# Eight first tiles as straight code with gathered first rows, and the up projection on both halves at once

### Which function is being tuned?

```python
# attention: q, k, v (2, 8, 576, 64), s (2, 8, 576)
cum = np.cumsum(np.maximum(s, 0.0), axis=-1)
scores = scale * q @ k.T + np.minimum(-(cum[:, :, :, None] - cum[:, :, None, :]), 0.0)   # causal
x = softmax(scores) @ v                       # as (1152, 512)

# layer 1: w_gate (512, 8), w1 (8, 512, 1024), w2 (8, 1024, 512)
logits = x @ w_gate
expert_idx = np.argmax(logits, axis=1)        # gate_w: softmax of the chosen one
for e in range(8):
    mask = expert_idx == e
    out[mask] = gate_w[mask, None] * (np.maximum(x[mask] @ w1[e], 0.0) @ w2[e])

# layer 2: domain_probs (1152, 4), w1 (4, 512, 1024), w2 (4, 1024, 512)
p = domain_probs / (domain_probs.sum(-1, keepdims=True) + 1e-09)
for e in range(4):
    out += p[:, e:e + 1] * (np.maximum(x @ w1[e], 0.0) @ w2[e])
```

### Which lines change?

The order of the experts' first tiles and the form of the up product change; attention and the dense layer stay as they are.

- The rows of `x` are also stored in token order (`x_dram`). VectorE marks which token stands in each of the first 192 slots, TensorE turns the marks into token numbers, and two indirect DMAs gather those rows into `x_first` for expert 0. The ten scattering DMAs are issued after these two.
- The first tile of each of the eight experts is straight code. Experts with more than 192 tokens have the rest done ahead of these, in code that all engines jump over when no expert has more.
- In the up product one matmul sends both parts of `x` (384 columns) through the high weights, and one sends the high part (192 columns) through the low weights. The right half of the PSUM bank is copied to SBUF by ScalarE (`h1_right`) and added to the left half in place by VectorE, before ScalarE's ReLU and VectorE's low part.
- The sum over heads of the logits is made in part ahead of the last heads, and the warming matmuls ahead of the first tile are 16 and 8 in place of 80.

```diff
         def up_bank(ft):
-            return bank[ft % UP_BANKS][:, 0:TOK]
+            return bank[ft % UP_BANKS][:, 0:2 * TOK]
 
...
+        def any_more(eng):
+
+            eng.wait_ge(m["most_ready"], 1)
+            most = eng.value_load(most_of[0:1, 0:1], min_val=0, max_val=N)
+            return eng.If(most > TOK)
...
+            def store_x(b_, i0, i1):
+
+                rows = slice(b_ * S + START[i0], b_ * S + START[i1 - 1] + ROWS[i1 - 1])
+                sp.dma_start(x_dram[rows, :].rearrange("(i p) d -> p i d", p=ROWS[i0]),
+                             x_nat[0:ROWS[i0], b_ * NT + i0:b_ * NT + i1, 0:DM]).then_inc(m["x_stored"], 16)
+
+            sp.wait_ge(m["norm_done"], 2 * PAIR_UNITS)
+            store_x(0, 0, 1)
+            store_x(0, 1, NT)
+            W1S, W2S = (0, 1, 2, 3), (4, 5, 6, 7)
             stream(1, 1, W1S)
-            sp.wait_ge(m["route_ready"], 3)
+            for i in range(NT):
+                sp.wait_ge(m["norm_done"], 3 * PAIR_UNITS + NT + (i + 1))
+                store_x(1, i, i + 1)
...
+            with any_more(sp):
...
+                                load_rows(more_start(end, j), "more_x_rows_loaded")
...
+            stream(1, 1, W2S[:2])
             sp.wait_ge(m["scattered"], 16 * RT)
             sp.wait_ge(m["slots_zeroed"], 16)
-
...
+            load_rows(expert_value(sp, off_of, 1, 0, N), "x_rows_loaded")
             sp.dma_start(pay[:, :, :], x_slots[0:N, DM:XROW].rearrange("(t p) c -> p t c", p=P)).then_inc(m["p2_loaded"], 16)
...
-                            load_tile(tile_start(own, j))
-                    load_tile(offset_of(nxt))
-
-            with sp.Fori(0, E1 - 2) as e:
-                expert(e, e + 1, (e + 1, e + 1, False), (e + 2, e + 2, False))
-            expert(E1 - 2, E1 - 1, (E1 - 1, E1 - 1, False), (E1, 0, True))
-            expert(E1 - 1, 0, (E1, 0, True), (E1 + 1, 1, True))
+            stream(1, 1, W2S[2:])
+            stream(2, 2, W1S)
+            for e in range(1, E1):
+                if e < E1 - 1:
+                    sp.wait_ge(m["xT_psum"], (e + 1) * 2)
+                    load_rows(expert_value(sp, off_of, e + 1, 0, N), "x_rows_loaded")
+                n1, n2 = e + 1, e + 2
+                stream(n1, n1 % E1, W2S, n1 >= E1)
+                stream(n2, n2 % E1, W1S, n2 >= E1)
...
+            pool.wait_ge(m["x_stored"], 16 * (2 + NT))
+            pool.wait_ge(m["first_id_ready"], 1)
+            for g_ in range(TURNS):
+                pool.indirect_dma_start(x_first[:, g_, :], None, x_dram[:, :],
+                                        bass.IndirectOffsetOnAxis(first_id[0:ROWS_T, g_:g_ + 1], 0)).then_inc(m["first_loaded"], 16)
             pool.wait_ge(m["payload_in"], 16 * 2 * B)
             pool.wait_ge(m["route_ready"], 1)
             for r in range(RT):
...
+                split_lo_last(e + 1, (e + 1) % 2, DVE_PIECES)
...
-            def tile(col, split=None):
-
-                t = act.snap(T, min_val=0, max_val=E1 + MAXT)
+            def h1_high(t, ft, more):
+                act.wait_ge(m[more + "h1_sum"], t * KF + (ft + 1))
+                sc.activation(h1T[:, ft % (LAG + 1), 0, :], up_bank(ft)[:, 0:TOK], ACT.Relu).then_inc(m[more + "h1_hi"], 1)
+
+            def tile(t, col, more="", last=False, split=None):
+
                 for ft in range(KF):
-                    act.wait_ge(m["h1_psum"], t * KF + (ft + 1))
-                    sc.activation(h1T[:, ft % (LAG + 1), 0, :], up_bank(ft), ACT.Relu).then_inc(m["h1_hi"], 1)
-                    if split is not None and ft < KF - 1:
-                        split_hi(*split, ft)
-                x_hi(t + 1)
+                    act.wait_ge(m[more + "h1_psum"], t * KF + (ft + 1))
+                    if more:
+                        alone(act)
+                    sc.activation(h1_right[:, ft % 2, :], up_bank(ft)[:, TOK:2 * TOK], ACT.Copy).then_inc(m[more + "h1_right"], 1)
+                    if ft > 0:
+                        h1_high(t, ft - 1, more)
+                    if split is not None and ft > 0:
+                        split_hi(*split, ft - 1)
+                h1_high(t, KF - 1, more)
+                if not last:
+                    x_hi(t + 1)
                 if split is not None:
                     split_hi(*split, KF - 1)
...
+                                tile(t, more_start(end, j), "more_", True)
+                                act.reg_add(T, T, 1)
+                        alone(act)
+                    alone(act)
+                alone(act)
+
...
+            def partial_logits():
+
+                dve.wait_ge(m["norm_done"], 3 * PAIR_UNITS + NT)
+                ve.tensor_reduce(r_["lg"][:, 0:NT, :], by_expert(0, 0, H), AX.X, ALU.add).then_inc(m["partial_logits"], 1)
+                ve.tensor_reduce(head_logits[:, NT:RT, H * E1:LOGITS], by_expert(NT, 0, H - 2), AX.X,
+                                 ALU.add).then_inc(m["partial_logits"], 1)
 
...
-            then(ve.tensor_reduce(r_["lg"][:, :, :], head_logits[:, :, :].rearrange("p r (h e) -> p r e h", h=H), AX.X, ALU.add))
+            dve.wait_ge(m["partial_logits"], 2)
+            then(ve.tensor_reduce(r_["lg"][:, NT:RT, :], by_expert(NT, H - 2, H + 1), AX.X, ALU.add))
...
             then(ve.tensor_tensor(r_["eq"][:, :, :], lg, over_e(mx), ALU.is_equal))
-            then(ve.tensor_tensor(r_["sh"][:, :, :], lg, over_e(mx), ALU.subtract))
 
             then(ve.tensor_tensor(r_["val"][:, :, :], r_["eq"][:, :, :], descending[:, :, :], ALU.mult))
             then(ve.tensor_reduce(c_["mv"][:, :], r_["val"][:, :, :], AX.X, ALU.max))
             then(ve.tensor_tensor(r_["one"][:, :, :], r_["val"][:, :, :], over_e(c_["mv"][:, :]), ALU.is_equal))
-            for b_ in range(B):
-                then(ve.memset(r_["one"][64:P, b_ * NT, :], 0.0))
-            then(ve.tensor_copy(onehot[:, :, :], r_["one"][:, :, :]))
-            then(ve.tensor_reduce(e_["cnt"][:, :], r_["one"][:, :, :].rearrange("p r e -> p e r"), AX.X, ALU.add))
-            ve.tensor_copy(oh_sum[:, :], e_["cnt"][:, :]).then_inc(m["onehot_ready"], 1)
+            dve.wait_ge(m["sums_cleared"], 4 + B)
+            ve.tensor_tensor(onehot[:, :, :], r_["one"][:, :, :], valid[:, :, :], ALU.mult).then_inc(m["onehot_ready"], 1)
+            ve.tensor_tensor(r_["sh"][:, :, :], lg, over_e(mx), ALU.subtract).then_inc(m["shift_ready"], 1)
+            dve.wait_ge(m["onehot_ready"], 1)
+            then(ve.tensor_reduce(e_["cnt"][:, :], onehot[:, :, :].rearrange("p r e -> p e r"), AX.X, ALU.add))
+            ve.tensor_copy(oh_sum[:, :], e_["cnt"][:, :]).then_inc(m["counted"], 1)
+            dve.wait_ge(m["rank_ready"], 1)
+            rank = bank[2][:, 0:RT * E1].rearrange("p (r e) -> p r e", r=RT)
+            then(ve.scalar_tensor_tensor(out=first_slot[:, :], in0=rank[:, :, 0], scalar=1.0, in1=onehot[:, :, 0],
+                                         op0=ALU.add, op1=ALU.mult))
+            for r in range(RT):
+                ve.tensor_scalar(in_first[:, r, :], slot_row[:, :], first_slot[:, r:r + 1], None,
+                                 ALU.is_equal).then_inc(m["first_ready"], 1)
...
-            rank = bank[2][:, 0:RT * E1].rearrange("p (r e) -> p r e", r=RT)
-            then(ve.tensor_copy(e_["all"][:, :], bank[2][:, 256:256 + E1]))
+            dve.wait_ge(m["token_psum"], 1)
+            ve.tensor_reduce(first_token[0:ROWS_T, :], half[3][0:ROWS_T, 0:2 * TURNS].rearrange("p (g v) -> p g v", v=2), AX.X,
+                             ALU.add).then_inc(m["first_step"], 1)
+            dve.wait_ge(m["first_step"], 1)
+            ve.tensor_copy(first_id[0:ROWS_T, :], first_token[0:ROWS_T, :]).then_inc(m["first_id_ready"], 1)
...
-            def tile(col, split=None):
-
-                t = dve.snap(T, min_val=0, max_val=E1 + MAXT)
+            def h1_low(t, ft, more):
+                dve.wait_ge(m[more + "h1_hi"], t * KF + (ft + 1))
+                ve.scalar_tensor_tensor(out=h1T[:, ft % (LAG + 1), 1, :], in0=up_bank(ft)[:, 0:TOK], scalar=0.0,
+                                        in1=h1T[:, ft % (LAG + 1), 0, :].bitcast(F32), op0=ALU.max,
+                                        op1=ALU.subtract).then_inc(m[more + "h1_lo"], 1)
+
+            def tile(t, col, more="", last=False, split=None):
+
                 for ft in range(KF):
-                    dve.wait_ge(m["h1_hi"], t * KF + (ft + 1))
-                    ve.scalar_tensor_tensor(out=h1T[:, ft % (LAG + 1), 1, :], in0=up_bank(ft), scalar=0.0,
-                                            in1=h1T[:, ft % (LAG + 1), 0, :].bitcast(F32), op0=ALU.max,
-                                            op1=ALU.subtract).then_inc(m["h1_lo"], 1)
-                    if split is not None and ft > 0 and (ft - 1) % 4 < 3:
+                    dve.wait_ge(m[more + "h1_right"], t * KF + (ft + 1))
+                    if more:
+                        alone(dve)
+                    ve.tensor_tensor(up_bank(ft)[:, 0:TOK], up_bank(ft)[:, 0:TOK], h1_right[:, ft % 2, :],
```

(153 more changed lines are left out.)

206 lines of the change are left out of this document (124 added, 82 removed).

### What does the profiler show before the change?

One profiled execution on the slowest core, in us unless ns is written; L12 is line 12 of the kernel. 1 busy time (PEld: TensorE's weight loads), 2 busy tenths in 40 slices (PEclk: granted clock), 3 DMA queues, 4 the chain that ended last, 5 costly groups with the idle time before them and its releaser, 6 DMA issues.

```text
span 765.4 us, 13990 instructions
## 1 busy us (share of the span) xinstructions
PE 726.6 (95%) x4788; PEld 658.1 (86%) x4789; DVE 318.8 (42%) x820; ACT 264.0 (34%) x632; POOL 159.8 (21%) x174
## 2 busy tenths in 40 slices
PE   6989998789889999998999999999999999999996
PEld 5777777579889999997999989999998999989995
DVE  4787777505446666665331223312144121212211
ACT  3777777205435565653311113211133111111110
POOL 4666667131212222221110001100011000001101
PEclk9899999899889999999999999999999999999999
DMA  7735513145545766664420003300021000001001
GB/s 188 217 90 160 163 24 114 47 150 167 159 160 192 229 218 219 220 219 133 133 77 0 1 1 114 106 0 0 0 82 27 0 0 0 0 0 41 14 27 41
DMA packets 56053, 71.45 MB, mean 93 GB/s; under 512 B 33968, under 2 KB 33968, under 8 KB 55504
## 3 DMA queue, kind: packets, MB, share of 16 engines
q1 hardware_dynamic: 54384, 65.01, 28.0%
q0 software_dynamic: 1456, 4.76, 1.7%
q10 hardware_dynamic: 176, 1.22, 0.5%
HBM read 65.78 MB, written 5.19 MB: 93 GB/s over the span
## 4 chain that ended last, share of the span: by engine, by line
PE 84%; issue 8%; POOL 3%; SPq 1%; DVE 1%; DMA 1%; ACT 0%; DVEq 0%; POOLq 0%; ACTq 0%
PE bank L1143 27%; PE wide L1154 26%; PE bank L1091 9%; PE wide L1103 5%; PE bank L1027 4%; PE bank L1009 3%; PE wide L961 3%; PE wide L1105 2%; PE bank L992 2%; POOL w_lo L484 1%; POOL x_slots L475 1%; PE wide L966 1%; SPq L291 1%; PE bank L1072 1%; PE wide L935 1%
## 5 line engine op out<-in xcount | busy, mean ns | idle before, releaser
L484 POOL TENSOR_TENSOR w_lo<-stages,w_hi 128x1024 fp32r<-128x1024 f32 x22 | 58.0, 2635 | 370.6 <-ACT w_hi L609 370.6
L1143 PE MATMUL bank<-x2Th,w_hi 128*128 128x384 f32 (+1 forms) x384 | 129.9, 338 | 3.3 <-DVE x2Tl L846 3.3
L1143 PE MATMUL bank<-x2Tl,w_hi 128*128 128x384 f32 (+1 forms) x384 | 130.1, 339 | 0.0
L1143 PE MATMUL bank<-x2Th,w_lo 128*128 128x384 f32 (+1 forms) x384 | 129.5, 337 | 0.0
L1091 PE MATMUL bank<-xT,w_hi 128*128 128x192 f32 x512 | 99.8, 288 | 7.9 <-issue 6.2
L609 ACT ACTIVATE w_hi<-stages 128x1024 fp32r<-128x1024 f32 x88 | 93.0, 1057 | 15.4 <-DMA stages<-in_moe_w 15.2
L1091 PEld LDWEIGHTS bank<-xT,w_hi 128*128 128x128 f32 x512 | 86.8, 205 | 8.5 <-issue 8.5
L641 ACT ACTIVATE h_0h<-bank 128x384 fp32r<-128x384 f32 x48 | 23.6, 492 | 189.5 <-PE bank L1143 189.5
L879 DVE SCALAR_TENSOR_TENSOR h_0l<-bank,h_0h 128x384 fp32r<-128x384 f32 x48 | 26.8, 558 | 142.2 <-ACT h_0h L641 142.2
L827 DVE TENSOR_TENSOR w_lo<-stages,w_hi 128x1024 fp32r<-128x1024 f32 x66 | 80.4, 1219 | 7.0 <-ACT w_hi L609 7.0
L879 DVE SCALAR_TENSOR_TENSOR h_1l<-bank,h_1h 128x384 fp32r<-128x384 f32 x48 | 26.8, 558 | 130.2 <-ACT h_1h L641 130.2
(11 more groups left out here) (165 smaller groups left out, 1259.0 us busy)
## 6 DMA issues: line engine op xcount, KB each, us to landing
stages<-in_moe_w SPq DMA_DIRECT2D x96, 512.0 KB, 4.1
cum_bc<-cum_dram SPq DMA_DIRECT2D x3, 1152.0 KB, 9.3
x_rows<-x_slots SPq DMA_DIRECT2D x9, 256.0 KB, 2.9
q_nat<-in_q SPq DMA_DIRECT2D x16, 128.0 KB, 2.7
k_nat<-in_k SPq DMA_DIRECT2D x16, 128.0 KB, 3.6
v_nat<-in_v SPq DMA_DIRECT2D x16, 128.0 KB, 2.6
cum_bc<-cum_dram ACTq DMA_DIRECT2D x1, 1152.0 KB, 7.5
x_rows<-x_slots SPq DMA_DIRECT2D x9, 128.0 KB, 2.9
```

Source lines behind the costliest of these rows:

```text
L484: g.tensor_tensor(w_lo[par][:, c], stage[3][:, :], w_hi[par][:, c].bitcast(F32), ALU.subtract).then_inc(lo_done[3], 1)
L1143: last = te.matmul(bank[ft % 2][:, 0:CHUNK], w1_of((w_hi, w_lo)[st][par], kk, ft * P, P), x_mv, start=(n == 0), stop=(n == 11))
```

### What were the times without the change?

| | us |
|---|---|
| median of 3 runs | 765.71 (762.59 to 766.67) |
| the profiled execution, its own time | 767.17 |
| its span | 765.4 |
| TensorE busy | 726.6 (95%) |
| VectorE busy | 318.8 (42%) |
| ScalarE busy | 264.0 (34%) |
| GpSimd busy | 159.8 (21%) |

### What was expected?

TensorE was taken to bound the kernel wherever the change acts, save in routing. The terms 13 + 13 + 1 + 9 - 4 gave 32 us off 765.7 us, so 734 us, range 724 to 747 us.

### Faster or slower?

The kernel now needs 4.6% less time.

| | before | after |
|---|---|---|
| median, us | 764.34 (762.59 to 766.67) | 729.03 (728.21 to 731.25) |
| ratio | 1 | 0.9541 (95% interval 0.9504 to 0.9578) |
| span of the profiled execution, us | 765.4 | 726.5 |
| first rows turned, us | 167.5 | 155.9 |
| first up product, us | 170.3 | 158.1 |

The kernel is 35 us faster in the medians and 38.9 us in the two traces: the profiled execution of before took 767.17 us, 2.8 us over its median, and that of after 728.21 us, 0.8 us under its own. Of the 38.9 us, 12.2 lie ahead of the first up product (170.3 against 158.1) and 27.0 in the eight tiles (184.8 us from first up to first dense product, against 157.9). The dense layer gave nothing.

A forecast was written before the change was run, and what follows sets the result against it.

The forecast's parts named there:

- 13, 13, 1, 9 and -4 us: Forecast gains from earlier turning, up product, last tile's dropped turn and straight code, less the added copy, add and longer chain.
- the earlier start: Routing, ahead of tile 0: gathering only expert 0's rows starts turning near 154.5 us in place of 167.5, 13 us gained.
- the pairs: Up product: taking the down step's form saves 0.20 us in each of 64 up steps, 12.8 us.
- the longer chain: From up to its low part, tightest at tile edges: added copy and add cost 3 to 4 us in all.
- The 1 us of turning: Last tile: it turns no rows any more, 0.8 us gained, entered as 1 in the sum.
- Straight code: The eight tiles: 181 us where eight steady ones take 165; about 9 of these 16 us come back, some clock loss stays.
- beside a loop edge: A tile's 23.70 us window there holds a 3.1 us gap and a clock of 0.86; a steady one took 20.70 us.
- all on the path: Routing: the 13 us by which turning starts earlier were all counted as time off the kernel.
- the whole of tile 0 as cover: Scatter behind the gather: it was claimed to be hidden behind tile 0; no separate cost was given.
- The feared 0.6 us in each step: Slower case, 64 up steps: longer chain delays TensorE, jumps and fetching cost 10 us more; ends at 777 us, chance 0.04.

The follow-up runs named there:

- three passes: The kernel after with the up product back in three passes of 192 columns, no right half, copy or add: 739.77 us, ratio to before 0.9655.

### Why was the prediction right, and where its terms were off?

The forecast was 734 us in a range of 724 to 747; the kernel took 729.03 us. **The main cause of the gain is that TensorE, which bounds the kernel, lost three kinds of dead time**: about 12 us of waiting ahead of the first expert tile (first up product at 158.1 us where it was at 170.3), 12.8 us in up steps of twelve short matmuls, each with its own weight load, where eight now do (an up step of 1.34 us is now 1.14 us, 64 times), and some 13 us of gaps and half clock that came with code which is jumped over. With 3 us of shorter turning, and less 1.6 us of new waits, they come to about the 38.9 us between the two traces.

Term by term the forecast had 13, 13, 1, 9 and -4 us; the traces have 12.2 for the earlier start, 12.8 for the pairs, 3 for turning, 13 for the skipped code and -1.6 for the longer chain. So the sum of 32 us was short of the traces by 7; it comes within 3 us of the 35 of the medians also because the traced run of the kernel before was 2.8 us slower than its median. The 1 us of turning counted only the turn that the last tile no longer makes, and not that eight matmuls of 96 columns take the place of four of 128 and four of 64.

**The pairs.** The forecast took 0.20 us a step from the down step, which already had that form. That was right to the digit: 1.14 us after. With only this part undone the kernel took 739.77 us, with steps of 1.34 us. Why a pair is cheaper was not said. Sending 128 columns in each of the twelve matmuls, not 192, moved the step only from 1.34 to 1.31 us, so at these widths a matmul costs 0.11 us whatever it sends. Three such matmuls cost 0.335 us; a pair of 384 and 192 columns does the same work in 0.285 us. That the 0.11 us are the weight load, which 384 columns hide, is the likely reading and not shown. The Trainium skill (TensorE: Matmul & The Clock Gate, LDWEIGHTS) gives a load time of the stationary columns over 1.2, which is 107 ns for 128; this case's 0.109 to 0.112 us a matmul is near it. But the records of these loads are 0.19 us long, laid over the matmuls, and the turning matmuls of 96 columns, each with a load of 128 columns of `x` in plain float32, followed one another every 0.082 us (0.66 us for eight). So 0.11 us is not a floor for every load.

**Straight code.** The forecast was 9 us, from a 3.1 us gap and a clock of 0.86 "beside a loop edge". This is the term most off, and its reason was wrong. It gave about 13 us. From the first up product of one tile to that of the next the kernel before took 25.87, 27.23 and 24.03 us, and then 20.84 us four times: 14.6 us over steady tiles, of which 6.2 us are two gaps and most of the rest half clock (granted clocks of 0.70 to 0.90 over 193 to 235 us). The kernel after took 21.91 us for tile 0 and then 18.87 us at a clock of 1.00. It kept the 1.7 us of half clock that both kernels have in tile 0, and the other 12.9 us are gone. (The rest of the 27.0 us of the tiles: 12.8 are the pairs' and some 3 the turns', which took 0.61 us where they took 0.92, and are seven and not eight behind the first; the new waits took 1.6 back.) The loop was not the cause. With TensorE's tiles back in a loop over pairs, and no code to jump over, the kernel took 727.77 us and had no gap. With straight code and a branch over a tile that never runs behind each of the first two tiles it took 736.22 us, with a gap of 4.18 us and a clock of 0.61 around it behind tile 0, and 1.4 us behind tile 1. And the kernel before, with nothing but the skipped tiles and their branches deleted, took 755.60 us against 765.17 us, without a gap. So the useful part of "straight code" is that the rare tiles were moved out of the way of the common ones. The Trainium skill (Runtime: NRT & Kernel Launch, Instruction fetch mechanics) says that a taken branch to a target outside the fetched pages breaks the sequential prefetch and stalls; the gap where code is skipped agrees. But the kernel before has it at the first two edges only, while later rounds of the loop pass the same branches without one. That fits code still held from the first round, but no trace here shows what is held.

**The gather.** Turning was forecast at 154.5 us and came at 155.9, so the mechanism was right. But taking the 13 us as "all on the path" was too much. With the gather undone the first rows were turned 10.5 us later and the kernel took 734.34 us, only some 5 us more (5.2 between the traces). The other 1.7 of the 12.2 us ahead of the first up product were there without it. About 1 us is lost to a wait of a down step in tile 0, which runs beside the scatter: the scatter lands at 169.8 us, only then are the last weight pieces of expert 1 asked for, and VectorE splits one of them ahead of the hidden values that TensorE needs. The forecast had said that the scatter had the whole of tile 0 as cover; it was almost enough. Another wait of 0.7 us, in the last tile, is also absent without the gather, but nothing ties it to the scatter. Another 3.3 us is clock: 0.91 in tile 0 and 0.80 at the start of the dense layer, both 1.00 without the gather. Whether the gather causes these two is open, the more so as the kernel without it has 72 warming matmuls ahead of tile 0 and not 16. The kernel with three passes has the gather too and ran both stretches at 1.00, and the kernel before had no gather and ran the dense start at 0.78.

**The longer chain of copy, add, ReLU and low part.** 3 to 4 us were set aside and 1.6 us of waits came. VectorE rose to 16.0 us of an 18.9 us tile, near the 15.5 us forecast, and stays below TensorE. The feared 0.6 us in each step did not come: in a steady tile TensorE was busy 18.90 of 18.90 us.

The parts undone one at a time (three passes, no gather, skipped code back) cost 10.7, 5.3 and 7.2 us in the medians, 23 us of 35. Two things that the traces show keep them from adding up to the whole: each kernel has another amount of half clock in tile 0 and at the start of the dense layer, worth 1.6 to 3.4 us, and the skipped code cost 9.6 to 11.3 us in the kernel before but 7 us when put back. These kernels were run beside the kernel before at 766.91 us, and the kernel after beside it at 764.34 us. Reckoned each from the kernel before beside it, the three undone parts cost 8.2, 2.7 and 4.6 us, and the kernel with the loop comes out 3.8 us faster than the straight code. So these costs are fixed to within some 3 us only.

### What carries over to other kernels?

Rare code belongs out of line: a branch over a body that never runs cost TensorE 3 to 4 us at three of four first passes, with a half-clock stretch behind, while a loop without such a body cost nothing. Where two products share their stationary operand, lay them so that fewer and wider matmuls do the work: at 128 and at 192 columns an fp32r matmul cost the same 0.11 us here, and a pair of 384 and 192 columns cost less than three of 192. And price an earlier start by the first dense (or last common) point of the trace and not by the start itself, because work that is moved behind the start can hold up the stage it lands in.

### What did the runs show that was not expected?

- Deleting code that never runs made the kernel before 1.3% faster (ratio 0.9867, 0.9827 to 0.9907).
- Twelve matmuls of 128 columns took 1.31 us and of 192 columns 1.34 us.
- The dense layer, the same code in all kernels, started at a granted clock of 0.78 (before), 0.80 (after), 0.63 (skipped code back) or 1.00 (no gather, three passes), in each behind a wait of 3.1 to 3.3 us. Between 0.80 and 1.00 over 8 us lie 1.6 us, for which these traces show no cause.
- With the gather the last scatter landed 5.9 us after it was begun, beside the weights of tile 0; without it the rows could be read back after 2.8 us.
